# Routing and expert layers in one block: shared PSUM banks, earlier register loads, eight VectorE operations fewer

**Profiler page.** The page is one execution under the profiler, slowest core; times in us unless marked ns, Lnnn a source line. Parts: engine busy times, 40 slices in busy tenths (PEclk is TensorE's granted clock), DMA queues, the critical chain, the costliest instruction groups (busy, mean ns, idle before and its releaser), DMA issues. The chain is left out here.

```text
span 575.7 us, 9048 instructions
## 1 busy us (share of the span) xinstructions
PE 540.8 (94%) x3162; PEld 469.0 (81%) x3163; DVE 399.8 (69%) x428; ACT 316.9 (55%) x558; POOL 274.4 (48%) x230
## 2 busy tenths in 40 slices
PE   7799999989579999999869999999999999999997
PEld 7798999878578999999757888888888888888885
DVE  5768786613714446656616999898889888888885
ACT  6668776726004244454416776756656565755653
POOL 7746453000221111100006999866666767667672
PEclk9899999989979999999979999999999999999999
DMA  9945371049725669999240122101100000100001
GB/s 286 319 166 159 119 237 41 2 153 372 279 66 203 240 217 388 394 395 388 75 155 24 55 60 68 56 0 52 41 19 0 1 1 1 73 1 0 1 1 73
DMA packets 41255, 74.59 MB, mean 130 GB/s; under 512 B 15727, under 2 KB 15727, under 8 KB 41216
## 3 DMA queue, kind: packets, MB, share of 16 engines
q1 hardware_dynamic: 38048, 65.11, 32.5%
q10 hardware_dynamic: 1728, 5.24, 2.7%
q0 software_dynamic: 1440, 3.73, 2.1%
HBM read 63.26 MB, written 11.80 MB: 130 GB/s over the span
## 5 line engine op out<-in xcount | busy, mean ns | idle before, releaser
L1488 DVE RECIPROCAL den<-den 128x512 f32<-128x512 f32 x48 | 160.9, 3352 | 31.6 <-POOL den L1290 31.5
L1290 POOL TENSOR_TENSOR den<-den,side 128x512 f32<-128x512 f32 x47 | 61.1, 1300 | 73.4 <-ACT den L1414 73.4
L1341 PE MATMUL moe_h_ps<-x_hi,work 128*128 128x512 f32 x376 | 94.2, 392 | 0.2 <-ACT x_hi L1395 0.2
L1341 PEld LDWEIGHTS moe_h_ps<-x_hi,work 128*128 128x128 f32 x376 | 70.5, 188 | 16.8 <-ACT x_hi L1395 0.4
L936 PEld LDWEIGHTS h_ps<-x_tok,w_sb 128*128 128x128 f32 x576 | 67.8, 197 | 3.9 <-issue 3.3
L936 PE MATMUL h_ps<-x_tok,w_sb 128*128 128x128 f32 x576 | 68.2, 281 | 2.5 <-issue 1.4
L1292 POOL TENSOR_TENSOR g<-g,square 128x512 f32<-128x512 f32 x48 | 62.6, 1304 | 5.1 <-ACT g L1419 5.1
L1408 ACT ACTIVATE square<-moe_h_ps 128x512 f32<-128x512 f32 x47 | 28.1, 597 | 61.2 <-PE moe_h_ps L1341 61.2
L1282 POOL TENSOR_TENSOR g_lo<-g,g_hi 128x512 fp32r<-128x512 f32 x47 | 61.0, 1298 | 0.1
L1360 PE MATMUL o_ps<-w_out_hi,g_hi 128*128 128x512 f32 x144 | 57.9, 402 | 0.3 <-ACT g_hi L1436 0.3
L1361 PE MATMUL o_ps<-w_out_lo,g_hi 128*128 128x512 f32 x144 | 56.7, 394 | 0.0
(11 more groups left out here) (192 smaller groups left out, 1033.3 us busy)
## 6 DMA issues: line engine op xcount, KB each, us to landing
w_raw<-in_w SPq DMA_DIRECT2D x32, 512.0 KB, 7.8
w_sb<-in_w SPq DMA_DIRECT2D x8, 2048.0 KB, 12.0
k_raw<-in_k SPq DMA_DIRECT2D x12, 512.0 KB, 3.9
q_raw<-in_q SPq DMA_DIRECT2D x12, 512.0 KB, 4.4
x_tok<-in_w_in ACTq DMA_DIRECT2D x8, 512.0 KB, 6.7
v_sb<-in_v SPq DMA_DIRECT2D x4, 768.0 KB, 6.5
rows_dram<-x_tok SPq DMA_DIRECT2D x2, 1536.0 KB, 6.0
mixed_dram<-x_tok SPq DMA_DIRECT2D x2, 1536.0 KB, 10.8
```

Of the source, the lines that this page charges most:

```text
L1290: pool.tensor_tensor(den[d][:], den[d][:], side[c % 2][:], ALU.add).then_inc(den_ready, 1)
L1341: mm = pe.matmul(bank(n), w[:, k, f], x[:, k, :], start=part == 0 and k == 0, stop=part == len(parts) - 1 and k == z.KD - 1)
L1488: nc.vector.reciprocal(den[d][:], den[d][:]).then_inc(inv_ready, 1)
```

**Timings so far.**

| | us |
|---|---|
| median of 3 runs (lowest, highest) | 581.22 (577.28, 581.29) |
| profiled execution, own time | 577.43 |
| profiled execution, span | 575.7 |
| TensorE busy in the span | 540.8 (94%) |
| VectorE busy | 399.8 (69%) |
| routing's VectorE chain, first to last start (L697 to L752) | 144.41 to 156.75 |
| VectorE's wait for TensorE before `slot_token` (L746) | 0.61 |
| filler after counting (L512), 24 passes | 147.39 to 150.26 |
| filler after the slot matmuls (L512), 24 passes | 155.54 to 160.09 |
| gathered rows on the DMA engines (q0) | about 158.5 to 160.0 |
| transposes of the first slot tile (L922) | 162.35 to 163.41 |
| its copy out of PSUM by ScalarE (L963) | 163.45 to 164.05 |
| first 64 expert matmuls (L936) | 164.52 to 174.18 |

**Computes.**

```python
N, D, E, F = (1536, 512, 8, 1024)
skip_score = x @ w_skip
do_compute = skip_score > 0
xc = x[do_compute]
logits = xc @ w_gate
e_idx = np.argmax(logits, axis=1)
probs = softmax(logits)                       # with 1e-9 in the denominator
gate_w = probs[np.arange(len(xc)), e_idx]
for e in range(E):
    mask = e_idx == e
    h = np.maximum(xc[mask] @ w1[e], 0.0)
    y[mask] = gate_w[mask, None] * (h @ w2[e])
out[do_compute] = xc + y
```

**Modification.** Routing and experts become one block, `mixture`, with no block end between them. The experts' banks `xT_ps`, `h_ps` and `y_ps` are those of routing's transposes and logits, and part of routing's scratch lies in `xs` and `w_route`, which are free at those times. VectorE reads logits and totals from PSUM without copying them; the expert index and the lateness mark are formed in one operation with e/8 in place of e; the rank is taken with a mask of -1 instead of a separate subtraction; the start of an expert's tiles is the running sum shifted by one column; the slot of a token without expert is a ninth column of the sum over experts. The integer counts are written ahead of the wait for the slot matmuls, and GpSimd loads its register before it issues the gather, the other engines after their last routing instruction. TensorE's first transposes now stand inside the loop over pairs, behind a branch and two more register loads. Filler matmuls are placed differently.

```diff
+            pool.memset(keep.not_before[:], -1.0).then_inc(masks_cleared, 1)
...
+            pool.affine_select(out=keep.not_before[:], in_=keep.not_before[:], compare_op=ALU.is_ge, fill=0.0, base=0,
+                               pattern=[[-1, P]], channel_multiplier=1).then_inc(ones_ready, 1)
...
+def mixture(nc, z, keep, w1, w2, rows_dram, mixed_dram, w_in, w_out):
 
     T, E = z.TT, z.E
-    WARM_COUNT, WARM_GATHER = 12, 12
+    WARM_MEMBER, WARM_COUNT, WARM_GATHER = 6, 5, 16
+    WARM_STEPS = (4, 8, 11, 14)
...
+        taken = [z.D, 0]
+
+        def scratch(flat, n, end, shape):
+
+            _, a, b = shape
+            begin, taken[n] = taken[n], taken[n] + a * b
+            assert taken[n] <= end
+            return flat[:, begin:begin + a * b].rearrange("p (a b) -> p a b", a=a)
...
+        route_xT = [early_scratch([P, z.KD, P]) for i in range(2)]
...
+        upto = late_scratch([P, E, T])
...
+        spot = late_scratch([P, E, T])
+        spot_m = late_scratch([P, E, T])
+
+        own_slot = late_scratch([P, E + 1, T])
...
+        reached = early_scratch([P, T, TILES + 1])
+        in_tile = early_scratch([P, T, TILES])
...
-            step(nc.vector.tensor_copy(logits[:], logits_ps[:, :, 0:E + 1]))
...
-            step(nc.vector.tensor_scalar(late[:], below[:], 0.0, float(E), ALU.is_lt, ALU.mult))
-            nc.vector.tensor_scalar(active[:], logits[:, :, E], 0.0, None, ALU.is_gt).then_inc(active_ready, 1)
-            step(nc.vector.tensor_tensor(rank_e[:], late[:], iota_e[:].unsqueeze(1).to_broadcast([P, T, E]), ALU.add))
...
-            step(nc.vector.tensor_copy(totals[:], totals_ps[:]))
...
-            step(nc.vector.tensor_tensor(ahead[:], upto[:], totals[:], ALU.subtract))
...
-            step(nc.vector.tensor_tensor(first_slot[:], tile_end[:], n_tiles[:], ALU.subtract))
...
-            step(nc.vector.tensor_tensor(slot[:], slot_a[:], slot_b[:], ALU.add))
...
-            step(nc.vector.tensor_copy(gate_high[:], slots_ps[:, 1, 0:z.SLOT_TILES]))
-            step(nc.vector.tensor_tensor(keep.slot_gate[:], slots_ps[:, 2, 0:z.SLOT_TILES], gate_high[:], ALU.add))
-            step(nc.vector.tensor_copy(keep.n_tiles[:], n_tiles[:]))
-            step(nc.vector.tensor_copy(keep.tile_begin[:, 0:E], first_slot[:]))
-            step(nc.vector.tensor_copy(keep.tile_begin[:, E:], tile_end[:, E - 1:]))
...
+        xT_ps = route_xT_ps[0]
+        h_ps = logits_ps[:, 0:z.FC, :]
+        y_ps = route_xT_ps[1][:].rearrange("p k t -> p (k t)")
...
+        def tiles(eng, first, start, body, last, middle=nothing, early=nothing, late=nothing, head=nothing):
...
+            eng.wait_ge(counts_ready, 2)
             n = eng.value_load(keep.tile_begin[0:1, z.E:z.E + 1], min_val=0, max_val=z.SLOT_TILES)
             first(n)
...
+                    if par == 0 and head is not nothing:
+                        with eng.If(pair < 1):
+                            head(n)
...
         @block.sync
         def _(sp):
...
                 sp.sem_inc(freed, 1)
+
+            load_w2_pieces(sp, z, keep, w2[0], None)
+            for e in range(2):
+                sp.dma_start(keep.w1_sb[e][:], w1[e].rearrange("(k p) f -> p k f", p=P)).then_inc(keep.w1_loaded[e], 16)
+            load_w2_pieces(sp, z, keep, w2[1], 0)
...
+            pool.wait_ge(counts_ready, 2)
+            n = pool.value_load(keep.tile_begin[0:1, z.E:z.E + 1], min_val=0, max_val=z.SLOT_TILES)
+            pool.wait_ge(keep.rows_stored, 32 * z.B)
+            pool.wait_ge(tokens_ready, 1)
+            gather_slots(pool, z, keep, rows_dram, 0)
...
+            for t in range(1, XS_RING):
+                gather(t)
...
+            keep_warm(pe, keep, xT_ps[:, 0, :], WARM_MEMBER)
+            pe.wait_ge(member_ready, 1)
+            pe.matmul(rank_ps[:], keep.not_before[:], member[:], start=True, stop=True)
+            pe.matmul(totals_ps[:], keep.ones[:], member[:], start=True, stop=True).then_inc(counted, 1)
+            for counted_steps in WARM_STEPS:
+                pe.wait_ge(chain, counted_steps)
+                keep_warm(pe, keep, xT_ps[:, 0, :], WARM_COUNT)
+
+            pe.wait_ge(pick_token_ready, 1)
+            pe.wait_ge(pick_gate_ready, 2)
+            for t in range(T):
+                if t % LANE_PIECE == 0:
+                    pe.wait_ge(lanes_ready, t // LANE_PIECE + 1)
+                mm = pe.matmul(slots_ps[:], lanes[:, t, :], pick[:, t], start=t == 0, stop=t == T - 1)
+            mm.then_inc(slots_done, 1)
+            keep_warm(pe, keep, xT_ps[:, 0, :], WARM_GATHER)
...
+            tiles(pe, nothing, nothing, body, last, head=first)
...
+            act.wait_ge(keep.rows_stored, 32 * z.B)
+            act.wait_ge(slots_done, 1)
...
+            dve.wait_ge(iotas, 8)
+            dve.wait_ge(parts_ready, 1)
+            dve.wait_ge(scored, T)
+            logits = logits_ps[:, :, 0:E]
+            skips = logits_ps[:, :, E]
+            parts = part_e[:].unsqueeze(1).to_broadcast([P, T, E])
+            step(nc.vector.tensor_reduce(top[:], logits, AX_X, ALU.max))
+            nc.vector.tensor_tensor(below[:], logits, te(top[:]), ALU.subtract).then_inc(below_ready, 1)
+            dve.wait_ge(below_ready, 1)
+
+
+            step(nc.vector.scalar_tensor_tensor(out=order[:], in0=below[:], scalar=0.0, in1=parts, op0=ALU.is_lt, op1=ALU.add))
...
+            step(nc.vector.tensor_reduce(expert[:], order[:], AX_X, ALU.min))
+            step(nc.vector.tensor_tensor(onehot[:], parts, te(expert[:]), ALU.is_equal))
+            nc.vector.scalar_tensor_tensor(out=member[:].rearrange("p e t -> p t e"), in0=te(skips), scalar=0.0, in1=onehot[:],
+                                           op0=ALU.is_gt, op1=ALU.mult).then_inc(member_ready, 1)
+            nc.vector.tensor_scalar(own_slot[:, E, :], skips, 0.0, NO_SLOT, ALU.is_le, ALU.mult).then_inc(none_ready, 1)
+
+            dve.wait_ge(exped, 1)
+            step(nc.vector.tensor_reduce(weight_sum[:], weights[:], AX_X, ALU.add))
+            step(nc.vector.tensor_scalar(weight_den[:], weight_sum[:], SOFTMAX_EPS, None, ALU.add))
+            nc.vector.reciprocal(gate[:], weight_den[:]).then_inc(gate_ready, 1)
+
+            dve.wait_ge(counted, 1)
+            flat = lambda a: a[:].rearrange("p e t -> p (e t)")
+            step(nc.vector.tensor_tensor_scan(flat(upto), flat(carry), flat(totals_ps), 0.0, ALU.mult, ALU.add))
+
+            step(nc.vector.tensor_tensor(over[:], et(upto[:, :, T - 1]), edges[:, 0:T].unsqueeze(1).to_broadcast([P, E, T]), ALU.is_gt))
+            step(nc.vector.tensor_reduce(n_tiles[:], over[:], AX_X, ALU.add))
+            step(nc.vector.tensor_tensor_scan(tile_end[:, 1:], one_e[:], n_tiles[:], 0.0, ALU.mult, ALU.add))
+
+            step(nc.vector.tensor_tensor(spot[:], rank_ps[:], upto[:], ALU.add))
+            step(nc.vector.scalar_tensor_tensor(out=spot_m[:], in0=et(first_slot), scalar=float(P), in1=spot[:], op0=ALU.mult, op1=ALU.add))
+            dve.wait_ge(none_ready, 1)
+            step(nc.vector.tensor_tensor(own_slot[:, 0:E, :], spot_m[:], member[:], ALU.mult))
+            step(nc.vector.tensor_reduce(slot[:], own_slot[:].rearrange("p e t -> p t e"), AX_X, ALU.add))
...
+            nc.vector.tensor_copy(keep.n_tiles[:], n_tiles[:]).then_inc(counts_ready, 1)
+            nc.vector.tensor_copy(keep.tile_begin[:], tile_end[:]).then_inc(counts_ready, 1)
+            dve.wait_ge(slots_done, 1)
+            nc.vector.tensor_scalar(keep.slot_token[:], slots_ps[:, 0, 0:z.SLOT_TILES], float(z.NOWHERE), float(z.N - 1), ALU.add, ALU.min).then_inc(tokens_ready, 1)
+            nc.vector.tensor_scalar(keep.slot_home[:], slots_ps[:, 0, 0:z.SLOT_TILES], float(z.NOWHERE), None, ALU.add).then_inc(tokens_ready, 1)
+            step(nc.vector.tensor_reduce(keep.slot_gate[:], slots_ps[:, 1:3, 0:z.SLOT_TILES].rearrange("p n i -> p i n"), AX_X, ALU.add))
```

More of the change, by code:

```diff
@@ L196, in _ @@
             pool.memset(keep.ones[:], 1.0).then_inc(ones_ready, 1)
-            pool.memset(keep.before[:], 1.0).then_inc(masks_cleared, 1)
+            pool.memset(keep.not_before[:], -1.0).then_inc(masks_cleared, 1)
             pool.wait_ge(masks_ready, 1)
@@ L787, in split_w2_low @@
         nc.vector.tensor_tensor(keep.w2_lo[:, f, :], keep.w2_raw[:, f, :], keep.w2_hi[:, f, :].bitcast(F32), ALU.subtract).then_inc(keep.w2_lo_ready, 1)
-def experts(nc, z, keep, w1, w2, rows_dram, mixed_dram, w_in, w_out):
+def mixture(nc, z, keep, w1, w2, rows_dram, mixed_dram, w_in, w_out):
+    T, E = z.TT, z.E
+    WARM_MEMBER, WARM_COUNT, WARM_GATHER = 6, 5, 16
+    WARM_STEPS = (4, 8, 11, 14)
+    TILES = z.SLOT_TILES + z.SLOT_TILES % 2
+    LANE_PIECE = T // 4 if T % 4 == 0 else T
+    NO_SLOT = float(2 * z.SLOTS)
     with ExitStack() as ctx:
@@ L797, in experts, with early_scratch, late_scratch @@
         sem = lambda name: ctx.enter_context(nc.semaphore(name))
+        taken = [z.D, 0]
[4 more added lines that the diff above has]
```

(189 more changed lines are left out.)

226 lines of the change are left out of this document (removed).

**Effect.** The kernel now needs 1.4% less time.

The changed kernel takes 571.72 us (median of 4 runs, 569.62 to 574.27), against 579.25 us for the kernel before in the same comparison. The ratio is 0.9862, 95% interval 0.9823 to 0.99: 1.4% faster, some 8 us. The profiled execution took 569.62 us, the fastest of the four; its span is 567.2 us against 575.7. VectorE has nine operations fewer on its page (419 instead of 428), not eight; seven of them stood ahead of `slot_token`, and two casts have moved in.

A forecast was written before the change was run, and what follows sets the result against it. The prediction took a single chain from last logits through the gather to TensorE's first expert matmuls as the bound, neither arithmetic nor transfers. Gains of 2.5 to 5.2 us, likeliest 4, from 581.22 us gave 577.0 us, range 573.0 to 580.8.

The forecast's parts named there:

- TensorE's register loads: At the block's end: three loads behind 16 filler matmuls, about 2.3 us from roughly 158.0, transposes near 160.3, 2.7 us gained.
- the clock: First 64 expert matmuls: longer filling may keep TensorE's clock up, 2.3 us more; held for even with a 2 us gap.
- The chain: VectorE's short operations ahead of the gather: six fewer give about 1.6 us, and the gather goes out at about 155.2.
- The copy: VectorE's copy of the gathered rows, held by "issue": in one block it could come 1.5 us earlier, beyond the chain's 1.6.
- the longer filling: Filler matmuls before the expert matmuls: may keep TensorE's clock up, which would give 2.3 us more.
- The strongest rival: Expert pairs: registers and extra branch cost TensorE what the barrier cost; clock falls in an earlier, longer gap; 583 us.

**Why the prediction was wrong.**

The prediction was 577.0 us with a range from 573.0 to 580.8; the kernel takes 571.72. The sign and the parts it named were right, but the gain was put at about half its size: 2.5 to 5.2 us, likeliest 4, where the two traces show 7.2 us between VectorE's first operation on the logits and the second slot tile (37.08 to 29.88 us) and the timed runs a ratio of 0.9862 (0.9823 to 0.99). Two of its steps failed and one term was missing: TensorE's register loads were put behind the fillers (0.7 us), the clock was entered at half (1.2 us), and a long branch before the second tile was put at nothing (1.5 us).

The main cause of the measured gain is that this one stretch, in which the whole kernel hangs on a chain of short steps, lost 7.2 us. Of these, 2.3 us are TensorE's clock over the first 64 expert matmuls (9.67 to 7.41 us); 1.6 us are VectorE's shorter chain (11.33 to 9.73 us from the first operation to `slot_token`); 1.5 us are one branch of TensorE's sequencer; 1.2 us are the copy of the gathered rows, which in one block follows the gather's issue in 3.60 us instead of 4.99, less 0.2 us by which that issue came later; 0.6 us lie between the copy and the first expert matmul, where the register loads no longer stand between transposes and matmuls. From the second tile's start on, the kernel takes 394.2 us before and 394.1 after, so nothing of it was given back.

- **The chain was sized rightly, if miscounted.** Six operations fewer ahead of `slot_token` were put at 1.6 us; there are seven fewer, and the two traces show 1.6. With the shorter chain alone, two blocks kept, the chain took 10.24 us, and with one block and the old fillers 10.41, because the clock had fallen by the slot matmuls (2.33 and 2.51 us instead of 1.83). With the new fillers it took 9.73 to 9.74 us in all four traces that have them. So VectorE's part is 1.6 us, and the new fillers kept up to 0.7 us of it from being lost in these traces; the prediction gave them no part in the chain.
- **The copy was sized rightly too.** It was to begin 1.5 us sooner after the gather; it began 1.4 us sooner, and its wait is now ended by the DMA (4.58 us "<-DMA") where it had been "issue" in all kernels with two blocks (5.0 and 6.2 us). From the gather's issue the copy came after 5.0 to 5.4 us in the three kernels with two blocks and after 3.6 to 3.7 in the five with one.
- **TensorE's register loads did not wait for the fillers.** This step failed: three loads behind 16 filler matmuls were to end at 160.3 us. The sequencer did not wait for the array to finish the fillers. In the changed kernel the fillers ran from 152.73 to 156.55 us, and the first and the last of the three loads began at 154.4 and 156.2, while they ran:

```profile
L704 PEldq TENSOR_LOAD <-tile_begin x1: 489/489/489, 154.4 to 154.4; - x1
```

```profile
L710 PEldq TENSOR_LOAD <-tile_begin x8: 295/300/309, 156.2 to 262.3; - x8
```

  The first transposes were released by the copy, 1.81 us after the last filler. Measured from the first operation on the logits the first expert matmul came 3.4 us sooner (20.11 to 16.68), not 2.7. Where the loads stand still matters: with the transposes ahead of the loop, two loads fell between transposes and matmuls and cost 0.6 us (2.58 us from the copy to the first expert matmul instead of 2.01).
- **The clock was held for an even chance, on half of the reason.** It came whole, 9.67 to 7.41 us, so a term of 2.3 us was entered at half. The prediction credited the longer filling and took the gap behind it for the doubt. It was the gap: with the new fillers and two blocks the 64 matmuls took 9.96 us, with one block and the old fillers 7.41. With one block and only 6 fillers behind the slot matmuls, idle 4.19 us before the transposes, the granted clock fell from 1.00 to 0.50 (1.2 GHz) within the gap, and they took 9.25 us. So a long enough gap lets the clock fall in one block too. What TensorE did ahead of the 64 matmuls, in the eight traces:

| kernel | idle before transposes, us | idle before matmuls, us | both | 64 matmuls, us |
|---|---|---|---|---|
| before | 2.26 | 1.11 | 3.37 | 9.67 |
| two blocks, shorter chain | 1.78 | 1.41 | 3.19 | 8.75 |
| two blocks, shorter chain, new fillers | 1.79 | 1.44 | 3.23 | 9.96 |
| one block, 6 last fillers | 4.19 | 0.87 | 5.06 | 9.25 |
| one block, changed kernel | 1.81 | 0.88 | 2.69 | 7.41 |
| one block, transposes ahead of the loop | 0.24 | 1.44 | 1.68 | 7.41 |
| one block, old fillers | 0.25 | 0.87 | 1.12 | 7.41 |
| one block, old fillers, 18 more far ahead | 1.29 | 0.87 | 2.16 | 7.41 |

  Neither column of idle time separates the kernels by itself (1.78 and 1.79 us with the clock lost, 1.81 with it held). The two together do: 3.19 us and more in the four that lost it, 2.69 and less in the four that held it. That is one trace each; no kernel in one block was run with a gap near 3 us, so that these 0.5 us alone decided between the changed kernel and those with two blocks is argued, not shown. Nor is the clock the same in every execution: the changed kernel and the one with the transposes ahead of the loop run the same instructions up to the end of the last 16 fillers, and these took 3.82 us at a granted clock of 1.00 in the one trace and 5.45 us, most of it at 0.50, in the other.

- **A long branch was not seen at all.** 1.5 us of the gain lie behind the first tile. TensorE's sequencer took 3.4 us over the branch that skips the code of an expert's second tile, the first time it was reached, and TensorE then stood idle 1.41 us. That row stood in the trace of before as "[1.41 <-issue]" and was read for its duration alone. The trace points to what the branch waited for: in the kernel before a packet of the instruction queue moved within it, at 176.8 us, and the branch ran from 175.9 to 179.3. The only packet of that queue in 176 to 178 us:

```profile
q8 instruction: 1, 0.02, 2.9%
```

  In the changed kernel such a packet moved at 164.0 us, 5 us ahead of the branch, which then took under half a microsecond. It is the same in the other traces: all three long branches have such a packet within them, 0.9 to 2.0 us after their start, and before all five short ones it moved 4.7 to 5.2 us ahead. The profile does not say whose instructions a packet holds. This is how the Trainium skill has it, in "Runtime: NRT & Kernel Launch", section "Instruction fetch mechanics": fetching runs ahead in sequence only, and a taken branch to code outside the fetched blocks has to wait for a DMA; the trace agrees, with 3.4 us for that wait. What decides is where the code lies. With one block and the old fillers, 24 instead of 42, the branch took 4.5 us; with the same late fillers and 18 more that end 43 us ahead of the branch, which restore the length of the code, it took 0.5 us, and the stretch fell from 32.91 to 30.10 us. The later start of that branch, 177.1 us instead of 173.0, is not the reason: with two blocks, the shorter chain and the new fillers it began at 176.4, half a microsecond from the 175.9 of the kernel before, and took 0.4 us. In all five traces with 42 fillers ahead of the loop the branch took 0.5 us or less, in all three with 24 it took 3.4 to 4.5 us, with one block or two. So this part of the gain came with the number of fillers, by luck of place, and not with the merging or the chain.
- **The strongest rival did not come.** It had the registers and the extra branch in each pair of experts cost what the block's end had cost, and the clock fall in a longer gap, for 583 us. The extra branch took at most 0.22 us of the sequencer and left no idle time in the expert loop, and the clock stayed at 1.00.

With these three put right, 0.7 us at the loads, 1.2 at the clock and 1.5 at the branch, the sum of about 4 us becomes 7.3, and from 581.22 us it gives some 573.9: still in the range, near its end. The other 2 us down to 571.72 belong to no term of it. In the traces 1.2 us lie ahead of the change, at VectorE's first operation on the logits. TensorE's and VectorE's instructions there are the same, and that point scatters by 3.5 us over the traces of kernels that add nothing ahead of it, so it is taken for scatter. That the time fell out of the range, and not only near its end, is thus in part luck.

Open stays how the 7.2 us would divide in slower executions, which have no traces. The trace of the changed kernel is that of its fastest run, with a mean granted clock of 0.985; its slowest, 574.27 us, had 0.976, and whether the 64 matmuls ran at full clock there is not known. Open stays too whether the shorter chain, which alone gained 4.1 us (2.2 to 6.0) in the timed runs and 1.7 in its trace, brought the higher mean clock that goes with part of this difference (1.6 us by an estimate from the runs' own clocks and times).

**What to carry to other kernels.**

Where a kernel hangs on one chain between two stages, put the end of a block and the register loads beside a transfer that has to be waited for anyway, and look at how long TensorE then idles before dense work: here TensorE's clock, lost in one such gap, cost 2.3 us. Fillers in front of a loop also move its code; read every "issue" gap and the longest time of each branch in the sequencer's rows before crediting a change with it, and after any change to the number of instructions.

**What was not expected of the hardware.**

- One forward branch took 3382, 3392 or 4466 ns where its median is 213 to 223, and 390 to 487 ns at most once 18 more filler matmuls lay ahead of it, wherever they lay. A packet of the instruction queue moved within each long one, and 4.7 to 5.2 us ahead of each short one.
- TensorE's sequencer loaded a register 1.7 us after the first of 16 fillers had begun, and 2.1 us before the last of them ended (154.4 against 152.73 and 156.55).
- The clock of the fillers did not foretell that of the work behind: in one block with the old fillers they ran from 156.88 for 5.22 us at a granted clock of 0.50, and the 64 matmuls from 163.88 on ran at 1.00:

```profile
159.00:161.00 2.00, 2.00 (x11) 2.00 (x11) 0.00 (x0) 0.00 (x0) 0.50 (x1) 0.50 0.36 102
...
163.00:165.00 2.00, 1.13 (x11) 1.13 (x11) 0.00 (x0) 0.60 (x1) 0.78 (x1) 1.00 0.23 45
```
